# A third piece size (222 tokens) for the experts of a fused attention, mixture-of-experts and gated feed-forward kernel

## What was changed

The list of sizes gets a third entry. All else follows from the list: one more copy of the piece's program with its branch per engine (two on ScalarE and VectorE, and as many for the peeled last expert), one more digit in the packed table entry, and five more steps of VectorE in the table. The gathers, the transposes and the split of the tokens stay at 342 columns.

```diff
 KD = DM // P
 KF = F // P
-SIZES = [270, 342]
+SIZES = [222, 270, 342]
 NT = SIZES[-1]
```

## The program it belongs to

```python
expert_idx = np.argmax(x @ w_gate, axis=1)
for e in range(E):                      # E = 8
    mask = expert_idx == e
    xe = x[mask]                        # as many tokens as chose expert e
    h = np.maximum(xe @ w1[e], 0.0)     # 512 -> 1024
    out[mask] = gate_w[mask, None] * (h @ w2[e])    # 1024 -> 512
...
return ((x @ w_a) * (x @ w_b)) @ w_out  # x is now the experts' output
```

## Where the time went without the edit

| | |
|---|---|
| median of 3 runs | 1025.1 us (1022.53 to 1025.19) |
| profiled execution, its own time | 1026.25 us |
| its span | 1024.6 us |
| TensorE (PE) busy | 962.3 us, 94% of the span |
| VectorE (DVE) busy | 666.5 us, 65% |
| ScalarE (ACT) busy | 516.4 us, 50% |
| GpSimd (POOL) busy | 511.8 us, 50% |
| TensorE clock granted, mean | 0.978 of full |

### One profiled run, no edit

How to read it: one execution, slowest core, us unless ns; L and a number is a source line. 1 busy time by engine, 2 the same in 40 slices (tenths; PEclk the granted TensorE clock), 3 DMA queues, 4 the chain that set the end, 5 groups by cost and what they waited for, 6 DMA issues and landing times.

```text
span 1024.6 us, 19397 instructions
## 1 busy us (share of the span) xinstructions
PE 962.3 (94%) x6596; PEld 844.7 (82%) x6597; DVE 666.5 (65%) x1230; ACT 516.4 (50%) x900; POOL 511.8 (50%) x376
## 2 busy tenths in 40 slices
PE   4899999999994998999998999999999999999995
PEld 3666666667663998999998999999999999999995
DVE  6888888888865233323335656788776888666662
ACT  5877778777862244544554443344344443433331
POOL 4435444443532605544337844656475665665433
PEclk9999999999996998999998999999999999999998
DMA  4132421422522434456655224111233122222201
GB/s 170 42 104 92 136 83 57 138 80 84 186 88 82 143 140 146 141 205 219 214 196 190 84 95 149 62 62 63 93 114 134 62 76 79 91 95 65 90 1 62
DMA packets 36242, 112.98 MB, mean 110 GB/s; under 512 B 6631, under 2 KB 20732, under 8 KB 32220
## 3 DMA queue, kind: packets, MB, share of 16 engines
q1 hardware_dynamic: 26172, 77.48, 22.0%
q0 software_dynamic: 4832, 28.71, 8.0%
q10 hardware_dynamic: 5184, 6.10, 1.7%
HBM read 97.56 MB, written 14.72 MB: 110 GB/s over the span
## 4 chain that ended last, share of the span: by engine, by line
PE 56%; POOL 3%; issue 3%; DMA 2%; DVE 1%; ACTq 1%; ACT 1%; SPq 0%; POOLq 0%; DVEq 0%
PE bank L1023 14%; PE bank L1025 14%; PE bank L1024 14%; PE bank L1177 5%; PE bank L1176 5%; PE bank L1178 5%; POOL weights_lo L1495 2%; PE bank L1092 1%; DMA weights_raw<-in_w 1%; DMA next_window_tokens<-ordered_tokens 1%; ACTq L953 1%; DVE weights_lo L1327 1%; POOL out L1595 0%; DMA chunk_raw<-in_w 0%; DMA rows<-token_rows,ordered_token 0%
## 5 line engine op out<-in xcount | busy, mean ns | idle before, releaser
L1023 PE MATMUL bank<-tile_hi,chunk_hi 128*128 128x384 f32 x504 | 171.1, 339 | 1.3 <-DVE a_sb L1392 0.7
L1025 PE MATMUL bank<-tile_hi,chunk_lo 128*128 128x384 f32 x504 | 170.6, 338 | 0.0
L1024 PE MATMUL bank<-tile_lo,chunk_hi 128*128 128x384 f32 x504 | 170.5, 338 | 0.0
L282 POOL TENSOR_TENSOR qk_lo<-raw_qk,qk_hi 128x704 fp32r<-128x704 f32 (+2 forms) x45 | 74.8, 1664 | 138.6 <-ACT qk_hi L514 138.6
L1351 DVE SCALAR_TENSOR_TENSOR h_lo<-bank,h_hi 128x270 fp32r<-128x270 f32 (+1 forms) x72 | 31.8, 453 | 151.3 <-ACT h_hi L1247 151.3
L493 ACT ACTIVATE exp<-scores,negmax_tau 128x576 f32<-128x576 f32 x144 | 103.3, 745 | 47.6 <-DVE negmax_tau L589 46.7
L589 DVE TENSOR_REDUCE negmax_tau<-scores 128x1 f32<-128x576 f32 x144 | 105.0, 755 | 21.8 <-PE scores L343 20.7
L1581 POOL TENSOR_TENSOR chunk_sums<-chunk_raw 128x512 f32<-128x512 f32 x36 | 64.6, 1795 | 93.7 <-DVE chunk_lo L1346 89.2
L609 DVE SCALAR_TENSOR_TENSOR probs<-scores,thresh,exp 128x576 f32<-128x576 f32 x128 | 100.0, 814 | 7.2 <-DVE thresh L596 3.1
L1276 ACT COPY product<-bank 128x384 f32<-128x384 f32 x72 | 34.6, 481 | 134.8 <-PE bank L1025 134.8
L1023 PEld LDWEIGHTS bank<-tile_hi,chunk_hi 128*128 128x128 f32 x504 | 94.5, 188 | 3.7 <-issue 1.0
(11 more groups left out here) (209 smaller groups left out, 2528.6 us busy)
## 6 DMA issues: line engine op xcount, KB each, us to landing
chunk_raw<-in_w SPq DMA_DIRECT2D x36, 768.0 KB, 4.3
weights_raw<-in_w SPq DMA_DIRECT2D x8, 2048.0 KB, 7.8
weights_raw<-in_w POOLq DMA_DIRECT2D x8, 2048.0 KB, 7.8
raw_qk<-in_qk SPq DMA_DIRECT2D x15, 1040.0 KB, 5.1
values<-in_vg SPq DMA_DIRECT2D x16, 392.0 KB, 3.1
tile_y<-ordered_yT SPq DMA_DIRECT2D x3, 1536.0 KB, 6.6
token_rows<-work SPq DMA_DIRECT2D x16, 256.0 KB, 2.6
ordered_yT<-y ACTq DMA_DIRECT2D x7, 540.0 KB
```

The costliest lines, as they stand in the source:

```text
L282: nc.gpsimd.tensor_tensor(lo[b][:, c0:c1], raw[b][:, c0:c1], hi[b][:, c0:c1].bitcast(F32), ALU.subtract).then_inc(s_split, 1)
L1023: nc.tensor.matmul(out, wh, ah, start=first, stop=False)
L1024: nc.tensor.matmul(out, wh, al, start=False, stop=False)
L1025: return nc.tensor.matmul(out, wl, ah, start=False, stop=last)
```

## Expected

The prediction took TensorE to bound the experts: 1025.1 us, minus 8 for two narrower pieces, plus 5.5 for choosing among three copies, gave about 1022.5 us, between 1015 and 1033.

## Timing with the edit

About level: a run takes 0.37% more time than it did.

The changed kernel takes 1029.02 us in the median of 7 runs (1025.15 to 1033.07), against 1025.33 us before (7 runs, 1022.53 to 1027.88): 1.0037 of the time, 95% interval 1.0020 to 1.0054, slower by 3.7 us. The traced execution was the quickest of its seven: 1025.15 us of its own, a span of 1023.5 us.

What follows compares the result with a forecast made beforehand.

Steps and rivals of the forecast that it cites:

- TensorE bounds the experts: In the steady part of a piece, ScalarE waits for TensorE before every block of results, so TensorE sets the time.
- waits of TensorE for h_lo: TensorE's waits for the first product's low part, 4.6 us in all, were said to belong to changes of experts.
- The worth of a narrow piece: 48 columns fewer save 21 ns a matmul, so the 192 matmuls of a piece save 4.1 us.
- the slope: Matmul time against columns: 72 columns, from 342 to 270, are worth 32 ns; assumed to hold below 270.
- The number of narrow pieces: Of seven pieces 270 wide, two were taken as likeliest to become narrower, for minus 8 us.
- The bound of five: 270 columns of the nine pieces are padding, so at most five pieces can lose 48 columns.
- the 8 us forecast: Matmul time saved on TensorE by two pieces becoming narrower: minus 8 us.
- The price of the third copy: Added branch and jump on each engine: 0.5 to 1 us at each of seven expert changes, plus 3.5 to 7 us.
- ScalarE's late start: At the change of experts ScalarE sits 2.13 us; a quarter to a half of that more was to reach TensorE.
- The rival named: Narrow matmuls lose the slope, two pieces save nothing, branches cost 7 us: 1032 us; slower overall had chance 0.32.

## Review

### Why the prediction was wrong

The main cause, outright: **the third copy of the code costs 3.5 us, and the three narrow pieces, which save 7.2 us of matmul time, bring nothing, because a loop of loads and weight splits on other engines paces the experts at 28 to 29.5 us each.** In that loop GpSimd gathers a piece's tokens and splits the upper weights into high and low parts; VectorE's split of the lower weights stands still until GpSimd is done; only then is the buffer free for the next 2 MB of weights, and only behind that load comes the load of token indices that the next gather needs. A kernel with a third copy that no expert uses took 1028.78 us, as long as the changed kernel (1029.02, and 1028.22 when run again). With the loop cut by one change in the order of SyncE's loads (the indices ahead of the weights), the narrow pieces were worth 6.8 us: 1016.22 us against 1022.99 us with the unused copy.

Point by point:

- **"TensorE bounds the experts" is the step that failed.** It was read from ScalarE waiting for TensorE before every block in the steady part of a piece. That is true of the steady part, and says nothing of the piece's middle and its ends, where TensorE itself waits. In one narrow piece GpSimd's series of four splits (9.4 us) held up VectorE's split of the next weights (6.46 us in place of 1.21), the last low part of the first product's results (h_lo) stood behind it, and TensorE lost 3.24 us there, and more at half its clock. What is saved in a piece's first half makes VectorE reach that split sooner and stand longer: in the same piece at 270 columns, with the unused copy, the split took 1.73 us. The series' start is set by the gather, the gather by the index load, and that by the 2 MB load issued before it. The sign of it stood in the trace of before: waits of TensorE for h_lo, 4.6 us in 5, which the prediction put down to the choosing of copies. Four of them (0.38 to 0.86 us) do stand a few blocks into a new expert; the fifth, 2.2 us, was a held-up split of 5.75 us in the eighth piece.
- **The worth of a narrow piece, 4.1 us, was mis-sized:** it is 2.4 us. From 342 to 270 columns a matmul falls by 32 ns (0.45 ns a column), from 270 to 222 by 12.5 ns (0.26 ns a column). The prediction said that no row reached below 270 and carried the slope on all the same. What flattens it was not tried.
- **The number of narrow pieces, two, was three.** The bound of five, from 270 columns of padding, held. Sum of both: 7.2 us, near the 8 us forecast, so these two errors cancelled by luck.
- **The price of the third copy, 3.5 to 7 us, was right in size (3.5 us measured with the unused copy) but only in part in its place.** The forecast laid it on seven changes of experts, through ScalarE's late start. Much of it is one wait of TensorE that the forecast did not have: a branch that takes 5.8 us, with TensorE standing 6.95 us ahead of the first piece, which the 222 copy now stands in front of. It takes the place of a wait of 4.13 us that the kernel before had ahead of the third piece. With the copies in another order the wait was 8.99 us, ahead of the third piece again, and the kernel took 1029.14 us. With a 2 MB load moved out of its way the wait was 4.74 us and the kernel took 1026.67 us. So it is on the path, its length depends on what else is being transferred, and the one other order tried did not remove it. Five of the six changes of experts after the third piece grew too, from at most 0.56 us of time without a releaser to between 0.8 and 1.3 us with narrow pieces, and between 0.6 and 1.0 us with the unused copy.
- **The rival named, that narrow matmuls don't keep the slope and save nothing while the branches cost 7 us, 1032 us,** had the right outcome of "save nothing" for a wrong reason: the matmuls are shorter, and the kernel waits for something else. The range, 1015 to 1033 us, held the time; the direction was missed.

Still open: how much of the 3.5 us is the code's arrival and how much the longer changes of experts, as single pieces of the traces differ by more than that (the eighth took 32.87 us before and 27.99 us with the unused copy); what sets the 5.8 us of the one branch, where the median of all is 0.21 us; and what the kernel with two sizes would take with the loop cut, which was not run, so that the whole change's worth without the loop is not known.

### What to carry to other kernels

Before an engine's work is cut, ask what releases the next stage's first transfer, and follow that chain around once: if it comes back to its start without passing the engine, and takes as long as the stage does, the chain sets the pace, and a shorter piece will be waited away. An engine that is awaited in the steady part is not yet the one that paces the stage; compare the distance of a recurring event (here GpSimd's series of splits, 28 to 29.5 us at either width of the pieces) between pieces of different sizes. And a small load that the next stage hangs on belongs ahead of a large one in its queue, and ahead of the wait that the large one needs: here that order turned narrow pieces worth nothing into narrow pieces worth 6.8 us.

### What the runs showed of the hardware

VectorE's split of weights, an operation with two SBUF inputs, stood still until a series of four GpSimd operations was over: it began in the second of them and had no turn before the fourth had ended, 6.46 us in place of 1.21, ending 1.09 us after the series. The 5.75 us one of the kernel before ended 1.09 us after its series too. In every piece of the narrow kernel with the loads reordered, where the two did not meet, it took 1.214 to 1.220 us.

TensorE's granted clock falls with such a wait. Windows of the second trace of the changed kernel (stretch, length, busy of PE, PEld, DVE, ACT, POOL, granted clock, DMA share, GB/s):

```profile
518.00:524.00 6.00, 2.76 (x24) 2.58 (x23) 6.00 (x3) 2.68 (x4) 4.85 (x3) 0.86 0.00 0
524.00:528.00 4.00, 3.42 (x16) 3.15 (x16) 4.00 (x6) 1.23 (x3) 0.00 (x0) 0.50 0.94 332
528.00:532.00 4.00, 4.00 (x32) 4.00 (x32) 0.75 (x2) 1.36 (x3) 0.00 (x0) 0.85 1.01 410
```

In the narrow piece with the held-up split, after standing 3.24 us, TensorE ran at 0.50 of full speed, 1.2 GHz in place of 2.4, from 524 to 528 us, and had 16 matmuls there (with a wait of 0.58 us among them) where the next 4 us, at 0.85, had 32: a held-up split costs its wait and then some microseconds at half speed. The same piece with the loads reordered has 1.00 throughout. That is why it took 31.22 us from its first matmul to the next piece's, in place of 24.70, and why the eighth piece of the kernel before took 32.87 us: there TensorE stood 2.21 us, and then ran at 0.59 and 0.56 of full speed from 549 to 557 us.

Code that TensorE jumped to for the first time came in by DMA while TensorE stood: 5.8 us in one branch, in a wait (332.9 to 339.8 us of the changed kernel's first trace) in which four packets of instructions moved (queue and kind, packets, MB, share):

```profile
q14 instruction: 3, 0.02, 1.1%
q8 instruction: 1, 0.02, 0.9%
```

Over the whole kernel the two instruction queues had 31 and 27 packets after the change against 29 and 25 before; which of them serves TensorE the trace does not say. (The Trainium skill, "Runtime: NRT & Kernel Launch", section "Instruction fetch mechanics", says that a taken branch to code outside the resident pages waits for a DMA. The trace agrees, as far as the packets inside the wait show.)
